# Two expert layers behind a gated scan: one tile's product left out, one DVE step and one load moved

### What does this kernel compute?

```python
# scan over 2 sequences of 5056 steps, D = 256
h = f[:, t] * h + i[:, t] * x[:, t];  y[:, t] = h
# layer 1: N = 10112 tokens, E = 8 experts, F = 1024; greedy by logit, at most N // E tokens for an expert
logits = x @ w_gate; assigned = ...
out[mask] = np.maximum(x[mask] @ w1[e], 0.0) @ w2[e]
# layer 2: each token to its best expert, with no limit on an expert's tokens
e_idx = np.argmax(logits, axis=1)
ye = np.maximum(x[mask] @ w1[e], 0.0) @ w2[e]
out[mask] = gate_w[mask, None] * eom[mask, e, None] * ye
```

### What was edited?

In layer 2, `fulls` holds for each expert the number of blocks whose second tile has a token; in the others TensorE does one product of constants in place of the second tile's 24, so that the semaphores count on. In layer 1 DVE computes the places behind the last `h_lo` of a block, no longer ahead of it. The list is loaded by ACT's queue in two parts, 128 of its 1024 columns and the rest, and the first gather takes its indices from the list itself; the other gathers copy both columns with one instruction.

```diff
+            one(v.tensor_scalar(cnt_f[:], cnt_f[:], float(P - 1), None, ALU.add)).wait()
+            one(v.tensor_copy(fulls[:], cnt_f[:])).wait()
+            one(v.tensor_single_scalar(fulls[:], fulls[:], (NB * P).bit_length() - 1, ALU.logical_shift_right))
...
         def moe_loops(eng, which, body, at_expert=None, piece=None, halves=False):
...
+                        full = eng.value_load(fulls[0:1, bass.ds(e + ws, 1)], min_val=0, max_val=BLOCKS2) if halves else None
...
             def second(g, ws, split):                      # TensorE
                 pe.wait_ge(m2["xlo"], g + 1)
                 hidden(m2, g, ws, range(FC))
                 turn_rows(m2, g + 1)
-                down(m2, g, ws)
+                i, full = split()
+                down(m2, g, ws, [0])
+                with pe.If(i < full):
+                    down(m2, g, ws, [1])
+                    pe.sem_inc(s_free, 1)
+                with pe.If(i >= full):
+                    pe.wait_ge(m2["zev"], g * NB + 2)
+                    nc.tensor.matmul(z_ps[1][:, 0:D], ones_bf[:], worse_bf[:, 0:D // E, :].rearrange("p t e -> p (t e)"),
+                                     start=True, stop=True).then_inc(m2["z"], 1)
+                    pe.sem_inc(s_free, 1)
...
             def first(g, ws, split):                       # DVE
                 with dve.If(g > 0):
                     weight1(g)
+                hidden(m1, g, range(7, FC))
+                with dve.If(g > 0):
                     place1(g)
-                hidden(m1, g, range(7, FC))
                 turned(m1, g + 1)
...
             moe_loops(pe, 1, first, weights_in)
+            pe.wait_ge(m1["xlo"], BLOCKS1 + 1)
             turn_z(BLOCKS1)
...
-                for s in range(NB):                        # POOL, gather
-                    nc.gpsimd.tensor_copy(idx[:, s:s + 1], inv(b * NB + s, s)).then_inc(m["idx"], 1)
-                apart(pool, m["idx"], b * NB + NB)
+                    nc.gpsimd.tensor_copy(idx[:], index).then_inc(m["idx"], 1)      # only for b > 0
+                    apart(pool, m["idx"], b)
+                    index = idx[:]
...
-            pool.wait_ge(m1["listed"], 16 * NB * BLOCKS1)
-            pool.dma_start(z_at[:], z_list.rearrange("(p c) a -> p (c a)", p=P)).then_inc(s_list, 16)
...
+            lists = z_list.rearrange("(p c) a -> p (c a)", p=P)                     # ACT
+            act.wait_ge(m1["listed"], 16 * NB * BLOCKS1)
+            act.dma_start(z_at[:, 0:COLS], lists[:, 0:COLS]).then_inc(s_list0, 16)
+            act.dma_start(z_at[:, COLS:LISTS], lists[:, COLS:LISTS]).then_inc(s_list1, 16)
```

More of the change, by code:

```diff
@@ L273, in gated_scan_moe_moe @@
         adj8 = sb("adj8", [P, E])
+        fulls = sb("fulls", [P, E], I32)
         starts = sb("starts", [P, E + 1], I32)
@@ L325, in gated_scan_moe_moe @@
         s_inv2 = sem("s_inv2")
-        s_list = sem("s_list")
+        s_list0 = sem("s_list0")
+        s_list1 = sem("s_list1")
         s_listed = sem("s_listed")
@@ L462, in known, with moe_loops @@
                                       skip_runtime_bounds_check_because="the branch and the shapes bound it")
-        def moe_loops(eng, which, body, at_expert=None, piece=None):
+        def moe_loops(eng, which, body, at_expert=None, piece=None, halves=False):
             with eng.Fori(0, E // 2) as pair:
@@ L497, in moe_loops @@
                         blocks = known(b1 - b0, 1, BLOCKS2)
+                        full = eng.value_load(fulls[0:1, bass.ds(e + ws, 1)], min_val=0, max_val=BLOCKS2) if halves else None
                         with eng.Fori(0, blocks) as i:
-                            body(known(b0 + i, 0, BLOCKS2 - 1), ws,
-                                 lambda: split_if(lambda: split(i, 2, PIECES // 2)))
+                            body(known(b0 + i, 0, BLOCKS2 - 1), ws, (lambda: (i, full)) if halves else
+                                 (lambda: split_if(lambda: split(i, 2, PIECES // 2))))
                         if piece:
@@ L556, in _, with gather @@
             nc.gpsimd.partition_all_reduce(ends_all[:], ends[:], P, RMAX).then_inc(s_ends, 1)
-            def gather(m, table, inv, width, b):
+            def gather(m, table, index, width, b):
                 if not isinstance(b, int) or b > 0:
@@ L569, in gather @@
                         out=rows[:, s, 0:width], out_offset=None, in_=table,
-                        in_offset=bass.IndirectOffsetOnAxis(ap=idx[:, s:s + 1], axis=0),
+                        in_offset=bass.IndirectOffsetOnAxis(ap=index[:, s:s + 1], axis=0),
                     ).then_inc(m["gather"], 16)
@@ L580, in gather1 @@
             def gather1(b):
-                gather(m1, y_rows, lambda t, s: inv1[:, bass.ds(t + NB, 1)], D, b)
+                gather(m1, y_rows, inv1[:, NB:2 * NB] if isinstance(b, int) and b == 0 else inv1[:, bass.ds(b * NB + NB, NB)], D, b)
             def store_z(g1):
@@ L622, in gather2 @@
             def gather2(b):
-                col = pool.value_load(col_no[0:1, bass.ds(b, 1)] if not isinstance(b, int) else col_no[0:1, b:b + 1],
-                                      min_val=0, max_val=LISTS - NB)
-                gather(m2, z_rows, lambda t, s: z_at[:, bass.ds(known(col + s, 0, LISTS - 1), 1)], D + PAY, b)
+                if isinstance(b, int) and b == 0:
+                    gather(m2, z_rows, z_at[:, 0:NB].bitcast(U32), D + PAY, b)
+                else:
+                    col = pool.value_load(col_no[0:1, bass.ds(b, 1)] if not isinstance(b, int) else col_no[0:1, b:b + 1],
+                                          min_val=0, max_val=LISTS - NB)
+                    gather(m2, z_rows, z_at[:, bass.ds(col, NB)], D + PAY, b)
             def second(g, ws, split):
@@ L636, in second @@
                     ).then_inc(m2["store"], 16)
-            pool.wait_ge(m1["listed"], 16 * NB * BLOCKS1)
-            pool.dma_start(z_at[:], z_list.rearrange("(p c) a -> p (c a)", p=P)).then_inc(s_list, 16)
-            pool.wait_ge(s_inv2, 1)
-            pool.wait_ge(s_list, 16)
             pool.wait_ge(m1["store"], 16 * BLOCKS1)
@@ L645, in _ @@
             pool.wait_ge(m1["turn"], BLOCKS1 + 1)
+            pool.wait_ge(s_inv2, 1)
+            pool.wait_ge(s_list0, 16)
             gather2(0)
+            pool.wait_ge(s_list1, 16)
             gather2(1)
@@ L937, in hidden, with down @@
                     last.then_inc(m["h"], 1)
-            def down(m, g, ws):
-                for s in range(NB):
+            def down(m, g, ws, tiles=range(NB)):
+                for s in tiles:
                     pe.wait_ge(m["zev"], g * NB + (s + 1))
@@ L1007, in second @@
                 turn_rows(m2, g + 1)
-                down(m2, g, ws)
+                i, full = split()
[8 more added lines that the diff above has]
+                    pe.sem_inc(s_free, 1)
             pe.wait_ge(s_inv2, 1)
             turn_rows(m2, 0)
-            moe_loops(pe, 2, second, weights_in)
+            moe_loops(pe, 2, second, weights_in, halves=True)
         @block.vector
```

### What does the profiler show before the change?

How to read it: one execution, slowest core, us unless ns; L and a number is a source line. 1 busy time by engine, 2 the same in 40 slices (tenths; PEclk the granted TensorE clock), 3 DMA queues, 4 the chain that set the end, 5 groups by cost and what they waited for, 6 DMA issues and landing times.

```text
span 1412.9 us, 35026 instructions
## 1 busy us (share of the span) xinstructions
PE 1252.1 (89%) x10329; PEld 1224.6 (87%) x10330; DVE 799.6 (57%) x2520; ACT 555.5 (39%) x1378; POOL 446.6 (32%) x603
## 2 busy tenths in 40 slices
PE   6895443979999999999999975899999999999996
PEld 6885432979999999999999975899999999999996
DVE  6997777946665656656666663443433444443332
ACT  3443221034344433444354322444444544454442
POOL 1003000024334343443433343343343444443333
PEclk9996565579999999999999997999999999999999
DMA  7993100002121212130313131213131132311111
GB/s 237 296 296 127 59 0 1 0 29 88 53 93 45 93 41 97 37 104 30 104 38 97 41 101 46 89 46 103 39 104 38 45 99 98 100 45 39 45 45 38
DMA packets 72307, 110.50 MB, mean 78 GB/s; under 512 B 10430, under 2 KB 57153, under 8 KB 72290
## 3 DMA queue, kind: packets, MB, share of 16 engines
q1 hardware_dynamic: 43090, 54.82, 11.6%
q0 software_dynamic: 18768, 45.12, 10.7%
q10 hardware_dynamic: 10432, 10.36, 2.3%
HBM read 78.34 MB, written 33.37 MB: 79 GB/s over the span
## 4 chain that ended last, share of the span: by engine, by line
PE 68%; DVE 14%; issue 9%; ACT 3%; DMA 2%; ACTq 1%; DVEq 1%; POOL 1%; POOLq 0%; SPq 0%
PE wide L947 27%; PE bank L935 23%; PE wide_a L935 6%; PE bank L912 2%; PE wide_a L964 2%; PE bank L926 2%; ACT w_hi L689 2%; DVE state L1082 2%; DVE feed L1069 1%; PE wide_a L957 1%; DVE x_in L1129 1%; DVE h_lo L1358 1%; DMA rows<-z_rows,idx 1%; ACT h_hi L702 1%; PE wide_a L813 1%
## 5 line engine op out<-in xcount | busy, mean ns | idle before, releaser
L1358 DVE SCALAR_TENSOR_TENSOR h_lo<-bank,h_hi 128x256 fp32r<-128x256 f32 x510 | 207.5, 423 | 426.7 <-ACT h_hi L702 416.1
L947 PE MATMUL wide<-w_hi,h_hi 128*128 128x256 f32 x1360 | 389.6, 286 | 12.9 <-DVE h_lo L1358 12.9
L947 PE MATMUL wide<-w_lo,h_hi 128*128 128x256 f32 x1360 | 378.3, 278 | 0.0
L947 PE MATMUL wide<-w_hi,h_lo 128*128 128x256 f32 x1360 | 378.2, 278 | 0.0
L935 PE MATMUL bank<-x_hi,w_hi 128*128 128x256 f32 x1020 | 295.1, 289 | 14.0 <-DVE w_lo L1433 5.9
L935 PE MATMUL bank<-x_hi,w_lo 128*128 128x256 f32 x1020 | 286.7, 281 | 0.0
L935 PE MATMUL bank<-x_lo,w_hi 128*128 128x256 f32 x1020 | 286.6, 281 | 0.0
L947 PEld LDWEIGHTS wide<-w_hi,h_hi 128*128 128x128 f32 x1360 | 255.7, 188 | 19.2 <-DVE h_lo L1358 19.1
L702 ACT ACTIVATE h_hi<-bank 128x256 fp32r<-128x256 f32 x510 | 190.1, 383 | 208.3 <-PE bank L935 190.1
L947 PEld LDWEIGHTS wide<-w_hi,h_lo 128*128 128x128 f32 x1360 | 256.6, 189 | 0.0
L947 PEld LDWEIGHTS wide<-w_lo,h_hi 128*128 128x128 f32 x1360 | 256.2, 188 | 0.0
(11 more groups left out here) (216 smaller groups left out, 2110.8 us busy)
## 6 DMA issues: line engine op xcount, KB each, us to landing
w_raw<-in_moe_w_dram SPq DMA_DIRECT2D x32, 1024.0 KB, 7.4
z_rows<-z POOLq DMA_DIRECT2D x40, 260.0 KB
f_in<-in_f_logit_dram SPq DMA_DIRECT2D x19, 512.0 KB, 5.3
x_in<-in_x_dram SPq DMA_DIRECT2D x19, 512.0 KB, 5.9
y_rows<-y_tok ACTq DMA_DIRECT2D x19, 512.0 KB, 3.8
rows<-z_rows,idx POOLq DMA_INDIRECT x94
out_dram<-o_rows,token_id POOLq DMA_INDIRECT x90, 2.5
rows<-y_rows,idx POOLq DMA_INDIRECT x84
```

The costliest lines, as they stand in the source:

```text
L947: last = nc.tensor.matmul(z_ps[s][:, 0:D], hs[:, k, s * P:(s + 1) * P], w2_of(w, ws, k), start=(k == 0 and n == 0), stop=(k == FC - 1 and ...
L1358: v.scalar_tensor_tensor(out=h_lo[:, k, :], in0=h_ps[k % HB][:, 0:NB * P], scalar=0.0, in1=h_hi[:, k, :].bitcast(F32), op0=ALU.max, op1=AL ...
```

### How long did it take before?

| what | value |
|---|---|
| time, median of 3 | 1409.85 us (1409.29 to 1412.56) |
| the profiled execution: time, span | 1414.84 us, 1412.9 us |
| TensorE busy | 1252.1 us, 89% |
| DVE, ACT, POOL busy | 57%, 39%, 32% |
| chain that ended last, by engine | PE 68%, DVE 14%, issue 9% |
| output stores of a tile (POOL, L633) | x90 |
| mean granted TensorE clock | 0.924 of full speed |

### Did it help?

Faster: a run takes 2.5% less time than it did.

The changed kernel takes 1374.7 us (median of 4, 1374.29 to 1379.3) against 1409.57 us before (1407.96 to 1412.56): ratio 0.9753, 95% interval 0.9737 to 0.977. That is 35 us less, where 29 were forecast. The profiled execution took 1375.08 us with a span of 1373.4 us; that of the kernel before took 1414.84 us, 5 us over its median, so the two traces lie 39.5 us apart.

The account below looks back on a forecast made before the run. The prediction took TensorE to bound the kernel in both expert layers, with one long gap between them. From 1409.85 us it took 13, 2 and 17 us off and added 3: 1381 us, range 1372 to 1393.

Parts of the forecast that it names:

- DVE's place computation held TensorE up: Layer 1: TensorE stood 0.48 us before a block's last down products, for h_lo behind the places; 30 times, 12.4 us.
- moving it costs nothing elsewhere: Layer 1: with h_lo computed first, about 1.4 us sooner, x_lo still comes as before, in time.
- Layer 1 gives 13 us: Layer 1: computing the last h_lo before the places gains 12 to 16 us, taken as 13.
- The list and its indices give 2 us between the layers: Between layers: index copy and wait (1.2 us) go, first eighth of the list lands about 1 us sooner; gain 2 us.
- Six or seven empty tiles of 2.7 us each, 17 us: Layer 2: 1408 empty places over eight experts mean six or seven empty second tiles, 2.7 us each; gain 17 us.
- Two outputs of ACT that come close together behind a left-out tile hold nothing up: Layer 2: behind each empty tile ACT's two outputs come together, but four PSUM banks hide them.
- The scalar load and the branches cost 3 us: TensorE's sequencer: added load and branches cost perhaps 3 us in all, since the first layer's branches show no gap.
- The rival: New branches drain TensorE's queue in 45 blocks, 0.8 us each: 36 us against 32 gained, 1414 us; chance of slower 0.02.

### Why the prediction came out right in sum, with three terms off

The main cause of the 35 us is the order on DVE in layer 1. With that alone the kernel took 1392.28 us against 1410.84 us, 18.6 us less, and TensorE's waits for the last low part of the hidden activations, 12.4 us in 30 waits from 330 us on before, were gone. That the sum came within 6 us is luck in part: two gains were put too small and one too large, by 5.6, 7.5 and 7 us.

- **That DVE's place computation held TensorE up, and that moving it costs nothing elsewhere: right but for small waits.** With it moved, block periods fell from between 13.6 and 13.95 us to 13.0 us in four of five blocks; in the fifth they had been 13.1 to 13.5 us. About 2 us of other waits came up in that layer.
- **Layer 1 gives 13 us: mis-sized, it gives 18.6 us by time and 20.6 to 21.4 us by the traces.** This step took the sum of idle times, 12.4 us. A wait was listed as 0.41 us on average, but the trace counts it from the end of the product before, which ends 0.16 us after the next could have started. Start to start, the stalled products came 0.57 to 0.77 us behind the one before, 0.69 us on average, where 0.12 us is usual, and the next one came another 0.1 us late. So a stall was worth 0.67 us on average, and the layer had 31 of them: 21 us.
- **The list and its indices give 2 us between the layers: right in kind, too small.** The load fell from 3.46 to 1.89 us on the chain, and the copy and its wait, 1.2 us, went; the gap shrank by 3.4 us. Each alone was worth about 3 us of the kernel's time. The prediction missed that the first gather of layer 1 loses its copy too, 1.3 us. Between the kernel with the order alone and the one that has order, list and indices lie 9.5 us, where the two parts by themselves explain some 6. The part ahead of layer 1 differed by up to 3.8 us more between the traces, without a changed line in it; why was not found.
- **Six or seven empty tiles of 2.7 us each, 17 us: right.** There were seven, and against a kernel that had the load and the branches but computed every tile they were worth 17.5 us, 2.5 us each. In layer 2 of the two traces it was 15.4 us.
- **Two outputs of ACT that come close together behind a left-out tile hold nothing up: right.** TensorE waits for no ACT in layer 2.
- **The scalar load and the branches cost 3 us: this step failed.** It argued that the first layer's branches show no gap. With load and branches and no tile left out the kernel took 10.7 us more than without them (8.5 us in layer 2 of the traces). The cost lies mostly not in the blocks, whose periods are the same two, but where the expert changes: TensorE's products were 0.4 or 0.9 us apart there, start to start, without them, 1.6 or 2.1 us with them. Some 0.5 to 1 us of each gap comes back, as a wait of TensorE for DVE a little later is gone. Taking out the third load of a number into a register, in a kernel that then left out an eighth tile, one with tokens, brought the gaps behind a left-out tile from 1.7 and 2.2 us to 1.0 and 1.6 us. Apart from the tile that was worth about 6 us by time and 9 us by layer 2 of the traces; 4 us of it are two falls of TensorE's granted clock behind gaps of 2.2 us. The left-out tiles' net is therefore 6.8 us, not 14.
- **The rival, that the branches drain TensorE's queue in each of the 45 blocks: wrong.** With the branches in, blocks without a change of expert kept their 11.34 and 11.75 us. The gap it described grew only at the seven changes of expert.

The error in layer 1 (5.6 us too little) and the one in the list and index part (7.5 us too little) more than covered the error in layer 2 (7 us too much); so 1374.7 us came out inside the range, 6 us under the forecast 1381 us. Step by step the kernels are 18.6 us apart for the order, 9.5 us for list, indices and what else differs from the order alone (1392.28 to 1382.80 us, 3 us of it not explained), and 6.8 us for the tiles, 34.9 us in all.

### What carries over to other kernels?

Measure a short stall of a pipelined engine from start to start, less its usual spacing, not by its listed idle time: here 0.67 us on average, with the late product behind it, against 0.41. Put what only a later stage reads behind what the busiest engine waits for, on the engine that feeds it. And price a scalar load at a loop's head as time in the open: leaving out seven 2.7 us tiles was worth 17.5 us, and telling TensorE which ones, by a load and a pair of branches, cost 10.7 us of that.

### What did the runs show of the hardware?

TensorE's granted clock fell from 2.4 to 1.2 GHz behind some of the longer gaps: its products then start 0.21 us apart in place of 0.12 us. Windows of TensorE just after changes of expert, in the changed kernel and then in the one with load and branches but every tile (stretch, its length, PE busy and count, granted clock, DMA share, GB/s). The first row stands behind the 6.9 us gap at the first change:

```profile
878.00:882.00 4.00, 4.00 (x19) 0.50 0.94 333
1051.40:1056.00 4.60, 4.58 (x39) 1.00 0.23 63
1097.40:1101.00 3.60, 3.60 (x22) 0.70 0.99 381
1190.50:1194.00 3.50, 3.48 (x18) 0.57 1.00 381
960.60:965.00 4.40, 4.40 (x37) 1.00 0.19 59
```

```profile
1105.70:1110.00 4.30, 4.30 (x23) 0.60 0.95 319
1152.00:1157.00 5.00, 3.72 (x32) 1.00 0.98 351
1202.70:1207.00 4.30, 4.26 (x36) 1.00 1.01 338
```

At the six later changes the falls follow spacings of 2.20, 2.21 and 2.11 us. Three others of 2.04 to 2.24 us were not followed by one, and none of the gaps of 1.73 us or less at a change was. A fall lengthened the period around the change by 2.0 us (12.67 us where 10.64 to 10.69 us stand without one). A full DMA load alone does not bring it on, as the last two rows show; but all the falls in these rows came with a DMA share of 0.94 or more, and whether load and gap act together was not tested. The Trainium skill's page "TensorE: Matmul & The Clock Gate", section "Why this matters for your kernels", advises against idle gaps between bursts of matmuls, and means longer ones than these; in this case gaps of 2.1 to 2.2 us were already followed by half the clock, and the measurement decides.

At a granted clock of 1.00 in both, blocks of layer 2 took either 11.34 or 11.75 us, with the down products of a block in 5.47 or 5.66 us; the longer ones stood mostly in the first blocks behind a change of expert, in every kernel. What divides them was not tested.
